# Two more masked keys per local window (94 to 96 rows), and the mask's second part requested earlier

**Trace summary.** The page is one execution under the profiler, slowest core; times in us unless marked ns, Lnnn a source line. Parts: engine busy times, 40 slices in busy tenths (PEclk is TensorE's granted clock), DMA queues, the critical chain, the costliest instruction groups (busy, mean ns, idle before and its releaser), DMA issues.

```text
span 525.1 us, 8265 instructions
## 1 busy us (share of the span) xinstructions
PE 488.1 (93%) x3144; PEld 440.2 (84%) x3144; DVE 249.2 (47%) x497; ACT 210.3 (40%) x549; POOL 49.9 (9%) x75
## 2 busy tenths in 40 slices
PE   7178199999899999999999999999999999999997
PEld 6166089898799999999999999999988888888885
DVE  4236355576964444445444324445656344444430
ACT  2246345655454333434343323333444223433331
POOL 2013123241320000000000000000000000000000
PEclk9669779999999999999999999999999999999999
DMA  8514941233214001004100022122122100000011
GB/s 298 181 65 126 327 173 32 88 89 91 69 38 131 21 20 30 28 18 146 30 23 1 1 76 87 40 81 68 53 75 67 61 21 21 20 21 20 21 39 41
DMA packets 26262, 37.27 MB, mean 71 GB/s; under 512 B 2116, under 2 KB 16180, under 8 KB 26224
## 3 DMA queue, kind: packets, MB, share of 16 engines
q1 hardware_dynamic: 25408, 34.50, 20.5%
q10 hardware_dynamic: 816, 2.25, 1.2%
HBM read 30.30 MB, written 6.29 MB: 70 GB/s over the span
## 4 chain that ended last, share of the span: by engine, by line
PE 80%; SPq 9%; DVE 4%; DMA 2%; ACT 2%; issue 2%; DVEq 0%; ACTq 0%
PE bank L844 25%; PE bank L871 23%; PE bank L990 11%; PE bank L963 11%; SPq L265 4%; SPq L247 4%; PE bank L786 3%; PE bank L801 2%; DMA mask<-mask_c 2%; PE bank L833 2%; PE bank L978 2%; ACT probs L423 1%; SPq L250 1%; DVE solu L743 0%; DVE stat L735 0%
## 5 line engine op out<-in xcount | busy, mean ns | idle before, releaser
L844 PE MATMUL bank<-x_hi,win_hi 128*128 128x384 f32 x256 | 89.4, 349 | 0.0
L844 PE MATMUL bank<-x_lo,win_hi 128*128 128x384 f32 x256 | 86.5, 338 | 0.0
L844 PE MATMUL bank<-x_hi,win_lo 128*128 128x384 f32 x256 | 86.5, 338 | 0.0
L871 PE MATMUL bank<-h_hi,wout_hi 128*128 128x384 f32 x256 | 85.7, 335 | 0.0
L871 PE MATMUL bank<-h_hi,wout_lo 128*128 128x384 f32 x256 | 85.6, 334 | 0.0
L871 PE MATMUL bank<-h_lo,wout_hi 128*128 128x384 f32 x256 | 85.6, 334 | 0.0
L638 DVE TENSOR_TENSOR sqr<-relu 128x384 f32<-128x384 f32 x64 | 37.5, 586 | 99.8 <-ACT relu L477 99.5
L477 ACT ACTIVATE relu<-bank 128x384 f32<-128x384 f32 x64 | 31.5, 492 | 113.4 <-PE bank L844 113.4
L844 PEld LDWEIGHTS bank<-x_hi,win_hi 128*128 128x128 f32 x256 | 48.5, 190 | 4.0 <-issue 3.4
L844 PEld LDWEIGHTS bank<-x_lo,win_hi 128*128 128x128 f32 x256 | 48.7, 190 | 0.0
L844 PEld LDWEIGHTS bank<-x_hi,win_lo 128*128 128x128 f32 x256 | 48.6, 190 | 0.0
(11 more groups left out here) (79 smaller groups left out, 740.2 us busy)
## 6 DMA issues: line engine op xcount, KB each, us to landing
win_raw<-w_in_t SPq DMA_DIRECT2D x8, 512.0 KB, 12.6
wout_raw<-w_out_t SPq DMA_DIRECT2D x8, 512.0 KB, 12.6
win_raw<-w_t SPq DMA_DIRECT2D x8, 512.0 KB, 3.6
v_ext<-vwin SPq DMA_DIRECT2D x24, 141.0 KB
out<-o_sb SPq DMA_DIRECT2D x12, 256.0 KB, 2.0
k_raw<-kT SPq DMA_DIRECT2D x7, 399.0 KB, 5.8
q_sb<-qT SPq DMA_DIRECT2D x24, 96.0 KB, 2.1
v_next<-vblk SPq DMA_DIRECT2D x4, 384.0 KB, 6.4
```

The lines of the kernel that those rows point to most:

```text
L844: last = nc.tensor.matmul(up_bank(n), win[a][:, f * WC + k * P:f * WC + (k + 1) * P], x[b][:, c % 2, k * CH:(k + 1) * CH], start=(k == 0 a ...
L871: last = nc.tensor.matmul(down_bank(d), wout[a][:, f * WC + d * P:f * WC + (d + 1) * P], h[b][:, n % 3, :], start=(f == 0 and a == 0 and b ...
```

**Timings so far.**

| | before |
|---|---|
| time, median of 3 runs | 526.18 us (525.91 to 526.33) |
| the profiled execution's own time | 526.93 us |
| its span | 525.1 us |
| TensorE busy (matmul) | 488.1 us, 93% |
| VectorE, ScalarE, GpSimd busy | 47%, 40%, 9% |
| mean granted TensorE clock | 0.971 |
| score matmuls (L786), 64x118 each | 288 of 275 ns and 96 of 267 ns, 26.8 us in all |
| moved by DMA | 37.27 MB, mean 71 GB/s |

**Task.**

```python
# attention: B, H, S, D = 2, 8, 768, 64; block 32, window 16
k_sum = k.reshape(B, H, nb, block, D).max(axis=3)
v_sum = v.reshape(B, H, nb, block, D).mean(axis=3)
scores_l = where(abs(i - j) < window, scale * q @ k.T, -1e9)
scores_s = scale * q @ k_sum.T + log(block)
a = exp(scores_all - max(scores_all)); a = a / (sum(a) + 1e-9)
x = a @ concat([v, v_sum])               # to 1536 x 512
# layer 1: w_in 512 x 2048, w_out 2048 x 512
x = square(maximum(x @ w_in, 0)) @ w_out
# layer 2: w_in 512 x 1024, w_out 1024 x 512
h = x @ w_in; solu = h * softmax(h)
out = layer_norm(solu) * g_ln @ w_out
```

**Patch.** The local window of a tile has 96 keys in place of 94 (`WIN`); the two more are masked. `KX` goes from 118 to 120, `UC` from 354 to 360, the padded keys from 798 to 800 columns, and the window values to 96 partitions. The mask's second part is requested after `load_vw_first(1)`, ahead of the first part of w_out, in place of after three parts of w_in and two of w_out. TensorE's wait for the identity moves from `turned(0)` to `means(0)`, the call ahead of it.

```diff
-WIN = QT + 2 * MARGIN
+
+WIN = QT + 2 * MARGIN + 2
+SE = S - QT + WIN
 KX = NB + WIN
...
-        k_raw = sb(att, "k_raw", [P, PPB, S + 2 * MARGIN], F32)
+        k_raw = sb(att, "k_raw", [P, PPB, SE], F32)
...
             load_w(win_raw, w_in_t, 0, win_in)
             load_vf(3)
             load_vw_first(1)
+            sp.dma_start(mask[:, UC + KX:], mask_c[:, UC + KX:]).then_inc(edge_in, 16)
             load_w(wout_raw, w_out_t, 0, wout_in)
             load_w(win_raw, w_in_t, 1, win_in)
             for u in range(UPC, UPC + PPB):
...
             load_w(wout_raw, w_out_t, 1, wout_in)
             load_w(win_raw, w_in_t, 2, win_in)
-            sp.dma_start(mask[:, UC + KX:], mask_c[:, UC + KX:]).then_inc(edge_in, 16)
...
             def turned(u):
-                if u == 0:
-                    pe.wait_ge(ident_in, 16)
                 pe.wait_ge(norm_ok, u + 1)
...
             def means(p):
+                if p == 0:
+                    pe.wait_ge(ident_in, 16)
                 pe.wait_ge(vf_in[p], 16)
...
-    k_pad = np.zeros((B * PPB, P, S + 2 * MARGIN), np.float32)
+    k_pad = np.zeros((B * PPB, P, SE), np.float32)
...
-    vp = np.zeros((B * PPB, S + 2 * MARGIN, P), np.float32)
+    vp = np.zeros((B * PPB, SE, P), np.float32)
```

**Forecast.** It took TensorE, busy 93% of the span, as the bound, so waits removed ahead of its later work shorten the end one for one: 526.2 - 29.2 (13.8 + 9.4 + 6) + 2.5 = 499.5 us, range 493 to 507 us.

**Outcome.** New time over old: 0.9565, so faster.

The changed kernel takes 503.27 us, median of 4 runs (502.64 to 504.0), against 526.24 us before on the same chip: ratio 0.9565, 95% interval 0.9548 to 0.9582. It is 23.0 us faster. The span of the profiled execution went from 525.1 to 501.8 us, TensorE's busy time stayed (488.1 and 486.9 us), its busy share rose to 97% and its mean granted clock from 0.971 to 0.993. So idle time and half-speed time went, not work.

What follows compares the result with a forecast made beforehand.

Steps and rivals of the forecast that it cites:

- The first pause goes: Before the first `values` matmul: nearly all of TensorE's 13.8 us wait for window values goes, with 96 rows over all engines.
- Two us of new waiting at the first `values`: At the first `values` matmul: 2 us of new waiting allowed, since some 5.9 MB has to arrive by about 17 us.
- The clock after the first pause, 3 us: TensorE's work after its wait for window values: kept at full clock instead of half, about 3 us less.
- The mask's wait goes, 9.4 us, because its request is earlier: At unit 8: VectorE's 9.4 us wait for the mask's second part goes, with the queue unblocked and the request before w_out.
- The clock after the second pause, 3 us: TensorE's work after the pause at unit 8: kept at full clock instead of half, about 3 us less.
- Two more columns, 0.5 us: In the 384 score matmuls, 26.8 us in all: two more columns cost 0.5 us.

**Why the prediction was right, and which steps missed.**

The main cause of the measured outcome: loads of 94 partitions ran on few DMA engines, and held up the sync engine's queue behind them; 96 partitions run on all. In the trace of before each such load ends with 2 semaphore updates, in that of the changed kernel with 16, and the first one lands at 29.3 us before and at 13.8 us after. With 96 rows and the mask still requested as late as before the kernel took 503.5 us, against 526.2 us before and 503.3 us with the whole change. With the 94 rows kept and each load cut into 80 and 14 rows, under an early mask, it took 503.1 us. The prediction named this mechanism and said 499.5 us, 493 to 507 us; 503.27 us is inside, 3.8 us above its likeliest case. It counted 0.5, 1.8 and 2.8 us of gain too much on three terms and 1.5 us too little on a fourth, so a part of the closeness is luck.

**The first pause goes.** Right. It gave TensorE's 13.8 us of waiting for window values to narrow transfers, from the low DMA rate around it and from a 96-row transfer that landed quickly. None of that wait is left, and the first `values` matmul starts 13.3 us earlier, at 16.1 us. The working behind it was not right: it set the 22 us that both head loads, 1,128 KB, take at 50 GB/s beside the end of the wait near 29 us. The wait is for the first load alone, 564 KB, which landed at 29.3 us; the second landed at 39.8 us. That the two times fit was luck.

**Two us of new waiting at the first `values`.** Too careful. The prediction left them because 5.9 MB had to arrive by 17 us. The window values landed at 13.8 us, when 4.1 MB had been moved, and TensorE came to them at 16.1 us, only 0.5 us later than before.

**The clock after the first pause, 3 us.** About right: from the first `values` to unit 8's scores the traces differ by 21.7 against 19.2 us, 2.5 us.

**The mask's wait goes, 9.4 us, because its request is earlier.** The prediction gave two grounds, the queue that no longer blocks and the earlier request; the first alone is enough. And the size was read from the wrong end. With the mask still requested late, but 96 rows, the kernel took 503.5 us: the request went out at 20.6 us in place of 49.2, because the queue no longer stood still, and the mask was there before it was needed. The early request matters only with 94 rows: alone it took the kernel from 526.2 to 518.1 us. The two parts of the change therefore don't add, since either one removes the second wait. And the wait is worth 7.6 us, not 9.4: VectorE was idle from 50.6 us, but unit 8's scores were not done before. In the changed trace the mask step comes 1.3 us after the scores start; at that distance it would have run at 52.4 us before, and it ran at 60.0.

**The clock after the second pause, 3 us.** This is the term that missed most. The step from unit 8's transposes to the second `up` gained 0.2 us. The prediction took the whole pause for a wait for the mask. But behind the mask TensorE waited another 2.2 us, listed as "issue", and before it 2.1 us for unit 8's own softmax; both stay. These pauses, 2.1 and 2.5 us with only 0.5 us of work between, were followed by a clock of 0.50 from about 41 to 48 us, so the first `up` step took 3.89 us (4.14 before, 2.08 at full clock). With GpSimd's copy of unit 9's keys put ahead of two weight tiles the 2.5 us went, the clock stayed at 1.00 from 35 to 45 us, the `up` step took 2.30 us, and the kernel 500.17 us.

**Two more columns, 0.5 us.** Not contradicted, not resolved. The part of the trace behind 51 us is 0.3 us longer, but 94 rows in split loads and 96 rows differ by less than their scatter.

Put right, the sum is 13.8 + 2.5 + 7.6 + 0.2, less 0.5 and 0.3, which is 23.3 us, as the spans have it.

**What to carry to other kernels.**

Where DMA engines show a share of 0.1 to 0.2 while an engine waits for a transfer, look at the partition count of that transfer before its size: pad it, or cut it (94 as 80 and 14), so that it divides well. A narrow transfer also delays every later request of its queue, so a late transfer elsewhere can be the same fault; repair the first and look again before moving requests about. Price a wait from when the waiting work's other inputs are ready, not from when its engine fell idle, and count on clock only if no pause stays behind the one that goes.

**What the runs showed of the hardware that was not expected.**

- One row less costs 8.3 us: 95 rows take 511.55 us and 96 take 503.27 us, with 94 rows and the early mask at 518.1 us.
- A narrow load can hold up the engine that issues behind it: one request for 512 KB of w_in kept the sync engine for 16.78 us with the two head loads of 94 rows ahead of it, 6.65 us with 95 rows and 3.26 us with 96.
- Pauses of 2.1 and 2.5 us with 0.5 us of matmuls between them were followed by 7 us at half clock. In the kernel with unit 9's keys first, TensorE was at half clock from about 30 to 33 us as well, behind shorter pauses, where the changed kernel's profiled execution was at full clock. The kernel with 96 rows and the late mask had the same dip from 30 to 33 us, and the one with 80 and 14 rows one from 29 to 36 us. TensorE's work up to there is nearly the same in all four kernels, so it seems that such a dip can fall differently from execution to execution, though no kernel was profiled twice to show it. The times of the kernel with unit 9's keys first spread from 498.35 to 502.15 us. One microsecond of it in the kernel with unit 9's keys first (columns as above):

```profile
30.00:31.00 1.00, 1.00 (x6) 0.90 (x4) 0.70 (x2) 0.51 (x2) 0.00 (x0) 0.50 1.04 383
```
